# Three-stage attention and FFN kernel: the opening rebuilt, with own buffers for two units' raw data and four pairs

**Profiler page.** The page is one execution under the profiler, slowest core; times in us unless marked ns, Lnnn a source line. Parts: engine busy times, 40 slices in busy tenths (PEclk is TensorE's granted clock), DMA queues, the critical chain, the costliest instruction groups (busy, mean ns, idle before and its releaser), DMA issues.

```text
span 1072.1 us, 24088 instructions
## 1 busy us (share of the span) xinstructions
PE 950.6 (89%) x9864; PEld 926.6 (86%) x9864; DVE 608.0 (57%) x1223; ACT 419.0 (39%) x801; POOL 247.0 (23%) x296
## 2 busy tenths in 40 slices
PE   0025788999999999999999999999999999999998
PEld 0024687989989989899899999999999999999998
DVE  5638568687685895868855466533433343434343
ACT  1101434535444454454454554333333333333332
POOL 5233532242322432324220143210101010101000
PEclk9999899999999999999999999999999999999999
DMA  8573761824527338354252224000000000000000
GB/s 191 139 139 59 170 116 35 187 56 118 106 57 162 60 82 156 60 133 88 48 125 58 58 67 125 1 1 24 23 1 23 1 23 1 23 1 23 1 23 23
DMA packets 164910, 74.62 MB, mean 70 GB/s; under 512 B 132864, under 2 KB 150976, under 8 KB 164800
## 3 DMA queue, kind: packets, MB, share of 16 engines
q1 hardware_dynamic: 154576, 57.15, 23.9%
q10 hardware_dynamic: 10224, 15.93, 6.6%
HBM read 51.12 MB, written 20.74 MB: 67 GB/s over the span
## 4 chain that ended last, share of the span: by engine, by line
PE 57%; DVE 3%; issue 1%; ACT 1%; ACTq 0%; DVEq 0%
PE acc_ps L481 9%; PE h_ps L481 9%; PE h_ps L483 9%; PE acc_ps L483 9%; PE h_ps L482 9%; PE acc_ps L482 9%; PE at_ps L442 1%; DVE prod L682 1%; PE at_ps L400 1%; PE at_ps L431 1%; DVE sS L686 1%; PE at_ps L412 0%; ACT g L623 0%; PE at_ps L383 0%; ACT g L626 0%
## 5 line engine op out<-in xcount | busy, mean ns | idle before, releaser
L790 DVE SCALAR_TENSOR_TENSOR h_ps<-g,h_ps 128x384 f32<-128x384 f32 x256 | 143.5, 560 | 274.5 <-ACT g L628 169.1
L543 ACT ACTIVATE g_hi<-h_ps 128x384 fp32r<-128x384 f32 x256 | 125.5, 490 | 133.5 <-DVE h_ps L790 133.0
L481 PE MATMUL h_ps<-x_hi,wa_hi 128*128 128x384 f32 x384 | 132.2, 344 | 20.3 <-DVE g_lo L796 20.2
L628 ACT ACTIVATE g<-h_ps,half_bias 128x384 f32<-128x384 f32 x128 | 74.5, 582 | 179.6 <-PE h_ps L483 179.6
L481 PE MATMUL acc_ps<-g_hi,wb_hi 128*128 128x384 f32 x384 | 136.0, 354 | 1.0 <-DVE x_mid L819 1.0
L623 ACT ACTIVATE g<-h_ps,half_bias 128x384 f32<-128x384 f32 x128 | 74.3, 581 | 148.5 <-PE h_ps L483 135.4
L483 PE MATMUL h_ps<-x_hi,wa_lo 128*128 128x384 f32 x384 | 130.4, 340 | 0.0
L482 PE MATMUL h_ps<-x_lo,wa_hi 128*128 128x384 f32 x384 | 130.3, 339 | 0.0
L483 PE MATMUL acc_ps<-g_hi,wb_lo 128*128 128x384 f32 x384 | 129.5, 337 | 0.8 <-issue 0.8
L482 PE MATMUL acc_ps<-g_lo,wb_hi 128*128 128x384 f32 x384 | 129.1, 336 | 0.0
L481 PE MATMUL acc_ps<-wa_hi,g_hi 128*128 128x384 f32 x384 | 128.7, 335 | 0.0
(11 more groups left out here) (105 smaller groups left out, 1705.8 us busy)
## 6 DMA issues: line engine op xcount, KB each, us to landing
pT<-d_p SPq DMA_DIRECT2D x32, 168.0 KB, 2.8
x_mid<-in_q ACTq DMA_DIRECT2D x32, 144.0 KB, 4.5
d_q<-x_mid SPq DMA_DIRECT2D x16, 288.0 KB, 2.5
d_k<-x_mid SPq DMA_DIRECT2D x16, 288.0 KB, 3.6
d_e<-prod SPq DMA_DIRECT2D x16, 288.0 KB, 3.3
tm<-d_q SPq DMA_DIRECT2D x64, 72.0 KB, 2.6
tm<-d_k SPq DMA_DIRECT2D x64, 72.0 KB, 2.6
kS<-d_e SPq DMA_DIRECT2D x64, 72.0 KB, 3.1
```

The costliest lines, as they stand in the source:

```text
L481: nc.tensor.matmul(out_ap, hi_l, hi_r, start=start, stop=False, skip_group_check=True)
L543: return nc.scalar.activation(dst, src, ACT.Copy, **kw)
L628: nc.scalar.activation(g[:, s % 2, :], h_ps[:, s % 2, 0:U], ACT.Relu, bias=half_bias[:, 1:2], scale=1.0).then_inc(s_sq, 1)
L790: nc.vector.scalar_tensor_tensor(full, g[:, s % 2, :], ops[0], full, ops[1], ops[2]).then_inc(s_g, 1)
```

**Old kernel.**

| | us |
|---|---|
| median of 3 runs | 1075.97 (1075.63 to 1078.85) |
| the profiled execution, own time | 1073.86 |
| its span in the trace | 1072.1 |
| busy in the span: PE / DVE / ACT / POOL | 950.6 / 608.0 / 419.0 / 247.0 |

**Computes.**

```python
def _attn_ref(q, k, v, alpha):              # 4 x 8 heads, 768 steps, head_dim 48
    for t in range(S):
        state = alpha[:, :, t, :, None] * state + einsum('bhd,bhe->bhde', k[:, :, t], v[:, :, t])
        y[:, :, t] = einsum('bhd,bhde->bhe', q[:, :, t], state)
x = attn_out.transpose(0, 2, 1, 3).reshape(3072, 384)
h = x @ w_in;   g = where(h >= 1, h, where(h <= -1, 0, (h + 1) ** 2 / 4));  x = g @ w_out      # d_ff 2048
h = x @ w_in2;  g = h * clip(h + 3, 0, 6) / 6;                              out = g @ w_out2
```

**Patch.**

- Raw q, k and alpha of unit 1 get buffers of their own in space that the FFN outputs take only later, and are loaded at the start. The four pairs of unit 0 get own buffers for tm, kS, v and pT, and two sets of PSUM banks.
- In the blocks of unit 0, DVE does some of the decays that POOL did, and POOL makes the end-keys. Decayed rows go to new buffers, and q and k are written to DRAM in two pieces each, before the last rows are done.
- The pairs of unit 0 run with rows 0 to 3 of unit 1 between them; rows 4 to 11 of unit 1 come under FFN steps 0 to 5, the pairs of unit 1 under steps 5 to 13, the blocks of unit 2 under 6 to 14, the pairs of unit 2 under 17 to 28. From unit 3 on the blocks keep almost their old steps.
- Weight groups: two raw buffers in place of three; groups 2 and 3 are loaded in the opening, groups 4 to 7 under steps 1 to 7; the low parts of groups 2 to 7 move from DVE to POOL. The layer-1 weights are stored by thirds of the columns, so layer 2 reads them as three runs of 128.

```diff
+def rows_table():
+    at = {0: [(1, 4), (1, 5)], 1: [(1, 6), (1, 7)], 2: [(1, "ends"), (1, 8)], 3: [(1, 9), (1, "keys")], 4: [(1, 10)],
+          5: [(1, 11)], 6: [(2, 0), (2, 1)], 7: [(2, 2)], 8: [(2, 3)], 9: [(2, 4), (2, 5)], 10: [(2, 6), (2, 7)],
+          11: [(2, "ends"), (2, 8)], 12: [(2, 9)], 13: [(2, "keys"), (2, 10)], 14: [(2, 11)]}
...
+def raw_table():
+    at = {2: [(2, "a")], 3: [(2, "k")], 4: [(2, "q")], 14: [(3, "a")], 15: [(3, "q")], 16: [(3, "k")]}
...
+def pair_slots(a):
+    if a == 1:
+        return (5, 7, 9, 11), (6, 8, 10, 12), 13
+    if a == 2:
+        return (17, 20, 23, 26), (18, 21, 24, 27), 28
+    first = FS * (a - 1)
+    return tuple(first + 3 * k for k in range(4)), tuple(first + 3 * k + 1 for k in range(4)), first + 12
...
+        def banks(n):
+            if n in (1, 3):
+                return h_ps[:, 0, :], h_ps[:, 1, :], acc_ps[:, 0, :]
+            return q_ps, k_ps, y_ps
...
+        W_LOAD = {1: 4, 3: 5, 5: 6, 7: 7}
+        W_HIGH = {0: 3, 3: 4, 5: 5, 7: 6, 9: 7}
+        W_LOW = {1: 3, 4: 4, 6: 5, 8: 6, 10: 7}
...
             # SP
+            write_k(0)
+            write_q(0)
+            write_e(0)
+            sp.wait_ge(s_qo, outs(0))
+            sp.wait_ge(s_ko, outs(0))
+            rows_in(sp, 0, first_tm[0])
+            sp.wait_ge(s_red, ROWS)
+            sp.wait_ge(s_dzero, 16 * PAIRS)
+            sums_out(sp, 0)
+            rows_in(sp, 2, first_tm[2])
...
             # PE
+            block_decays(0)
+            to_dims(0)
+            to_dims(1)
+            products(0)
+            products(1)
+            to_dims(2)
+            to_dims(3)
+            products(2)
+            products(3)
+            outputs(3)
+            for i in range(LAG):
+                up(i)
...
             # ACT
-            for j in range(STAGES):
-                load_w(act, j)
+            raw(act, home(1)[0], q, 1, second_rq)
+            raw(act, home(1)[1], k, 1, second_rk)
+            raw(act, home(1)[2], alpha, 1, second_ra)
+            for n in range(2, PAIRS):
+                values_in(act, n, first_v[n])
+            load_w(act, 0)
+            load_w(act, 1)
             act.wait_ge(s_const, 1)
+            block_decays(0)
+            w_high(0)
+            w_high(1)
+            act.wait_ge(s_eo, 32)
+            keys_in(act, 0, first_kS[0])
+            act.wait_ge(s_qo, outs(0))
+            act.wait_ge(s_ko, outs(0))
+            rows_in(act, 1, first_tm[1])
+            keys_in(act, 1, first_kS[1])
+            act.wait_ge(s_red, ROWS)
+            act.wait_ge(s_dzero, 16 * PAIRS)
+            sums_out(act, 1)
+            dims(0)
+            rows_in(act, 3, first_tm[3])
+            keys_in(act, 2, first_kS[2])
+            keys_in(act, 3, first_kS[3])
+            dims(1)
+            load_w(act, 2)
+            load_w(act, 3)
+            pair_out(0)
+            dims(2)
+            dims(3)
+            pair_out(1)
+            pair_out(2)
+            w_high(2)
+            pair_out(3)
...
             # DVE
+            row(0, 0)
+            for i in range(1, SUB):
+                first_keys(i)
+                row(0, i)
+            first_queries()
+            for i in range(SUB, 2 * SUB):
+                row(0, i)
+            first_second()
+            block_ends(0)
+            for i in range(2 * SUB, ROWS):
+                row(0, i)
+            row(1, 0)
+            w_low(0)
+            levels(0)
+            w_low(1)
+            states(0)
+            levels(1)
+            row(1, 1)
+            keep(0)
...
             # POOL
+            for i in range(1, SUB):
+                run_decays(0, i)
+            decay_queries(0)
+            whole_blocks(0)
+            third_queries(0)
+            second_queries(0)
+            third_keys(0)
+            first_ends()
+            tables(0)
+            behind(1, 0)
+            from_chunk(0)
...
```

More of the change, by code:

```diff
@@ L29 @@
 WRING = 6
-STAGES = 3
 FGROUP = 4
@@ L138, in gated_attention_ffn @@
         s_v = [sem("s_v0"), sem("s_v1")]
+        first_tm, first_kS, first_S, first_v = ([sem(f"{x}{n}") for n in range(PAIRS)] for x in (
+            "s_ftm", "s_fkS", "s_fS", "s_fv"))
         s_T, s_DTp = sem("s_T"), sem("s_DTp")
@@ L155, in gated_attention_ffn @@
         block = ctx.enter_context(nc.Block())
[L157 to L166, removed]
+        ROWS_AT, RAW_AT = rows_table(), raw_table()
+        A_AT = {s: PAIRS * a + k for a in range(1, UNITS) for k, s in enumerate(pair_slots(a)[0])}
+        B_AT = {s: PAIRS * a + k for a in range(1, UNITS) for k, s in enumerate(pair_slots(a)[1])}
@@ new lines, in gated_attention_ffn @@
+        V_AT = {pair_slots(a)[2]: a for a in range(1, UNITS)}
+        DT_AT = {FS * (b - 2) + (13 if b > 2 else 15) if b > 1 else 4: b for b in range(1, UNITS)}
+        TAB_AT = {s + (1 if b > 2 else 0): b for s, b in DT_AT.items()}
+        X_AT = {}
+        for a in range(1, UNITS):
+            for c, s in enumerate((pair_slots(a)[1][2], pair_slots(a)[1][3], pair_slots(a)[2])):
+                X_AT[s + 1] = (a, c)
+        W_LOAD = {1: 4, 3: 5, 5: 6, 7: 7}
+        W_HIGH = {0: 3, 3: 4, 5: 5, 7: 6, 9: 7}
@@ new lines, in gated_attention_ffn, with tm_here, kS_here, v_here @@
+        W_LOW = {1: 3, 4: 4, 6: 5, 8: 6, 10: 7}
+        def tm_here(eng, n):
+            if n < PAIRS:
+                eng.wait_ge(first_tm[n], 64)
+            else:
+                eng.wait_ge(s_tm, 64 * (n - PAIRS + 1))
+        def kS_here(eng, n):
+            if n < PAIRS:
+                eng.wait_ge(first_kS[n], 32)
+            else:
+                eng.wait_ge(s_kS, 32 * (n - PAIRS + 1))
+        def v_here(eng, n):
+            if n < PAIRS:
+                eng.wait_ge(first_v[n], 32)
+            else:
+                eng.wait_ge(s_v[n % 2], 32 * ((n - PAIRS) // 2 + 1))
@@ L187, in gated_attention_ffn @@
[L187 to L194, removed]
+            if j % 2 == 0:
+                cols = slice(f * P, (f + 1) * P)
+                return wa_hi[:, :, cols], wa_lo[:, :, cols], ring[j % WRING].rearrange("p (c n) -> p c n", c=KM)
@@ L222, in raw, with raw_here, rows_out, sums_out @@
                 eng.dma_start(dst, src).then_inc(signal, 16)
+        def raw_here(eng, b, signal, second):
+            if b == 1:
+                eng.wait_ge(second, 64)
+            else:
+                eng.wait_ge(signal, 64 * max(b, 1))
+        def rows_out(eng, t, r0, r1, dram, signal):
+            for h in range(2):
+                eng.dma_start(dram[h].rearrange("p (b r) d -> (p b) r d", r=ROWS)[:, r0:r1], t[:, h]).then_inc(signal, 16)
+        def sums_out(eng, h):
+            t0 = TROWS[h][0]
+            for i in range(4):
+                dst = d_p[t0 + i * ROWS:t0 + (i + 1) * ROWS].rearrange("j p c i -> (p c) j i")
+                src = sSh[i:P:4, h, 0:ROWS * ROWS].rearrange("p (j i) -> p j i", j=ROWS)
+                eng.dma_start(dst[:, :, i * ROWS:(i + 1) * ROWS], src).then_inc(s_So, 16)
@@ new lines, in rows_in, with keys_in @@
+        def rows_in(eng, n, signal):
+            p = ORDER[n % PAIRS]
+            for t, dram in ((0, d_q), (1, d_k)):
+                for h in range(2):
+                    eng.dma_start(tm_of(n)[0:TOK, t, :, h, 0:D], dram[h, p].rearrange("(t k) d -> k t d", k=TOK)).then_inc(
+                        signal, 16)
+        def keys_in(eng, n, signal):
+            p = ORDER[n % PAIRS]
+            for h, (r0, r1) in enumerate(TROWS):
+                eng.dma_start(kS_of(n)[r0:r1], d_e[h, p].rearrange("(c t) d -> t c d", t=CHUNK)).then_inc(signal, 16)
@@ L224, in _, with values_in @@
+        def values_in(eng, n, signal):
+            a, p = n // PAIRS, ORDER[n % PAIRS]
+            for h, (r0, r1) in enumerate(TROWS):
+                src = v[a // HALVES, 2 * p + h, (a % HALVES) * U:(a % HALVES + 1) * U, :]
+                eng.dma_start(vv_of(n)[r0:r1], src.rearrange("(c t) d -> t c d", t=CHUNK)).then_inc(signal, 16)
         @block.sync
         def _(sp):
[L226 to L229, removed]
@@ L231, in write_q, with rows_read @@
-            def write_q(b):
[L232 to L235, removed]
+            def rows_read(b):
+                if b == 1:
+                    for n in range(PAIRS):
+                        sp.wait_ge(first_tm[n], 64)
+                elif b:
+                    sp.wait_ge(s_tm, 64 * PAIRS * (b - 1))
+            def write_q(b):
+                hq, _, _, _, late, _, _ = home(b)
+                sp.wait_ge(s_qlate, b + 1)
+                rows_out(sp, late, 2 * SUB, ROWS, d_q, s_qo)
+                sp.wait_ge(s_q0, b + 1)
+                sp.wait_ge(s_q43, b + 1)
+                rows_out(sp, hq[:, :, 0:2 * SUB], 0, 2 * SUB, d_q, s_qo)
@@ L245, in write_e @@
-                for h in range(2):
-                    sp.dma_start(d_e[h].rearrange("p (b r) d -> (p b) (r d)", r=ROWS),
-                                 prod[:, h].rearrange("p r d -> p (r d)")).then_inc(s_eo, 16)
+                if b == 1:
```

(260 more changed lines are left out.)

524 lines of the change are left out of this document (285 added, 239 removed).

**After the run.** New time over old: 1.0025, so close to no change.

The changed kernel takes 1078.53 us (median of 20 runs, 1074.31 to 1080.07) beside 1075.42 for the kernel before: ratio 1.0025, 95% interval 1.0015 to 1.0036. It is a little slower. The range of 1037 to 1062 us missed it.

A forecast was written before the change was run, and what follows sets the result against it. Latency was taken to bound the opening and PE everything from the first FFN step on. Sum: 1076 - 33 (opening) + 7 (new stalls) = 1050 us, range 1037 to 1062.

The forecast's parts named there:

- the opening would end some 33 us sooner: Before the FFN steps: first up matmul at about 82 us instead of 115.45, 33 us sooner.
- the first transposes: Opening, unit 0's first pair: data written some 8 us sooner, so transposes start at about 46 us instead of 55.80.
- the four pairs with own buffers: Opening, unit 0's pairs: about 35 us instead of the 58 from 55.80 to 114.
- 7 us of new stalls: Unit 0's FFN steps: work moved to DVE and POOL and a higher DMA share give back 7 us.
- later units: FFN steps of the units after unit 0: they keep their PE work, with no term in the sum.
- The strongest way to the other side: Unit 0's steps: late weight groups and unit 1's round trip hold ACT's queue, 16 steps, 2.3 us each; 1080 us; slower 0.03.
- average busy shares: Unit 0's steps, 77.7 us: DVE busy 54 and POOL 27, so neither full after taking on the moved work.

**Why the prediction was wrong.**

- That the opening would end some 33 us sooner was right: the first up matmul came at 82.32 us, forecast 82, where it had been at 115.45. The two parts behind it were each off by 7 to 8 us and cancel, so the close match is luck: the first transposes came at 39 us, forecast 46, and the four pairs with own buffers took 43 us (39 to 82), forecast 35. Why the pairs took longer is open.
- The step that failed is the price under the first steps: the forecast gave back "7 us of new stalls" and took later units as unchanged. The stretch from the first FFN step's gate (DVE's first operation of a step) to the 36th, gates 0 to 35, took 198.0 us instead of 161.8, so the price measured 36 us, and 3 us in the units after. That is the whole gain, so the kernel came out at 1078.5 us instead of 1050.
- The main cause is that the second unit's blocks were put under the first steps. With rows 4 to 11 of unit 1 back ahead of the first step and all else as changed, the kernel took 1068.6 us (ratio to before 0.9949 against 1.0025): gate 0 came 14.0 us later, and the time from there to gate 35 was 24.3 us less. The deferral hid 14 us of rows and paid 24 for it.
- How it pays is seen first at step 9 (from gate 8 to gate 9). Its pair needs unit 1's block scores, which go to DRAM and back after row 11 (the trip), and SP issues the pairs' other loads behind the writes. In the kernel before, row 11 was done 7 us before the first up matmul, and PE waited 0.4 us at this place. Now row 11 comes one step before the pair's matmuls: PE stood 8.3 us, the granted clock was 0.50 from 130 to 140 us, and the step took 16.8 us instead of 4.5. With v alone issued earlier the step took 14.1 us and PE waited 9.0 us for tm; with unit 1's score writes left out (its pairs then read the scores of unit 0) the step took 6.5 us and the kernel 1067.1 us (ratio 0.9917). The trip is shown as the cause of that step's stall, about 10 us of the 24.
- Another 10 us of the 24 lie ahead of it, from gate 0 to gate 8 (40.5 us, and 30.4 with the rows back). There the rows stand in DVE's order between a step's gate and the low part of g (g_lo), which PE's next up matmuls wait for, and PE waited 2.1, 1.6 and 4.5 us for it; with the rows back it had no such wait there. The last 4 us lie behind gate 9.
- A smaller part is the weight splits on POOL: with the low parts of groups 3 to 7 back on DVE and all else as changed, the kernel took 1071.8 us (ratio 0.9982 against 1.0025). This gain does not add to the others: with v first and unit 2's raw loads moved besides, the kernel took 1071.6 us.
- The remaining 12 of the 36 us stand in the run with the rows back as well: 9 of them from gate 21 to gate 35, which took 71.3 us in that run and 62.3 before. There unit 3's blocks start at the schedule's step 18 instead of 16. In two further kernels that differ in this start, its raw loads and unit 2's pairs beside it, these steps took 73.2 and 63.1 us, and the kernels 1081.4 and 1071.5; which of the three counts was not separated. The forecast had missed this: its sum took the later schedule to be the old one.
- The strongest way to the other side was named with the right time, 1080 us, but not quite the right waits, so the match is partly luck: it put the loss on weight groups and on ACT's queue. Unit 1's trip was among its causes, and it was SP's in-order queue that carried it. Moving unit 2's raw loads from ACT to SP, with v first and the weight splits on DVE, gave 1071.6 us, no better than v alone (1069.9).
- Why it was not seen beforehand: average busy shares were added (DVE 54 us of 77.7, POOL 27) and found to leave room. What counted was the order: which rows stand between a gate and its g_lo, and how many steps lie between the last row of a unit and the first pair that reads its scores, one where the trip takes about 11 us (from the first score write, 122.8 us, to the scores read at 133.9, in the run with v first).
- Open: with step 9 mended by leaving the writes out, the time from gate 9 to gate 35 was 2.8 us longer, so not all that is mended at one step is kept. Also open is the loss of 3 us after gate 35. It comes in jumps of 1 to 3 us, about one a unit, partly won back. One jump lies at unit 4's block ends, where a block's decays now stand together on POOL: three small DVE operations took 2.7 us where they took 0.6 before. That this is the cause is not shown.

That last reading from the timeline of DVE, before and then after:

```profile
311.44 0.22 DVE L693 TENSOR_TENSOR eT<-dpT 128x32 f32<-128x32 f32 x1
311.57 0.19 DVE L694 COPY eT<-dpT 128x32 f32<-128x32 f32 x1
311.79 0.22 DVE L696 TENSOR_TENSOR eT<-dpT,eT 128x32 f32<-128x32 f32 x1
```

```profile
309.93 0.78 DVE L939 TENSOR_TENSOR eT<-dpT 128x32 f32<-128x32 f32 x1
310.62 1.02 DVE L940 COPY eT<-dpT 128x32 f32<-128x32 f32 x1
311.68 0.94 DVE L942 TENSOR_TENSOR eT<-dpT,eT 128x32 f32<-128x32 f32 x1
```

**What to carry to other kernels.**

Work moved out of an opening is not free because the engines below it have idle time. Look which gate it stands ahead of in each engine's order. Count the steps between its last operation and the first reader, and compare them with the trip that lies between (here 11 us against one step). In an in-order DMA queue, put loads that depend on nothing ahead of writes that wait, and then look for what takes the place of the mended wait, because moving one load only made the next one the longest. Time the steps one by one in both traces; a lead that melts at a few steps tells where to look, as the sums of busy time do not.

**What the runs showed of the hardware.**

A DVE operation beside a POOL operation can take as long as that one. In the changed kernel's trace, POOL, then DVE:

```profile
110.49 4.01 POOL L1294 TENSOR_TENSOR wa_lo<-spare,wa_hi 128x1536 fp32r<-128x1536 f32 x1 [5.80 <-ACT wa_hi L719]
```

```profile
111.14 3.77 DVE L963 TENSOR_TENSOR x_mid<-x_mid,ebl 128x384 f32<-128x384 f32 x1
```

The same operation took 0.55 us in the run with the rows back ahead, where POOL was idle; here it ended 0.4 us after POOL's.

```profile
96.86 0.55 DVE L962 TENSOR_TENSOR x_mid<-x_mid,ebl 128x384 f32<-128x384 f32 x1
```

The Trainium skill, page "SBUF — State Buffer", section "SBUF: two separate sides", has a lock on a pair of ports that DVE and POOL share: whichever of the two starts first, a DVE operation with two SBUF inputs or a POOL operation that reads SBUF, holds it for the whole instruction, and the other waits. This trace agrees: POOL started first, at 110.49 us, and DVE's operation ended behind it. Taking these splits off POOL brought the kernel from 1078.5 to 1071.8 us (ratio 1.0025 to 0.9982); how much of that is this stretching and how much the time of the splits in POOL's own order was not separated.
